# Leaving out TensorE's dummy products behind the warm-up, in a chunked attention with two feed-forward layers

**Profiler page.** One profiled execution on the slowest core, in us unless ns is written; L12 is line 12 of the kernel. 1 busy time (PEld: TensorE's weight loads), 2 busy tenths in 40 slices (PEclk: granted clock), 3 DMA queues, 4 the chain that ended last, 5 costly groups with the idle time before them and its releaser, 6 DMA issues.

```text
span 837.5 us, 12387 instructions
## 1 busy us (share of the span) xinstructions
PE 831.4 (99%) x5097; PEld 701.4 (84%) x5097; DVE 541.1 (65%) x922; ACT 355.1 (42%) x619; POOL 6.2 (1%) x10
## 2 busy tenths in 40 slices
PE   8999999999999999999999999999999999999998
PEld 7788888888998888888888888888888888888897
DVE  6756654335546343345558888877887778777886
ACT  4534342223323222333454545544464446444554
POOL 2000000000000000000000000000000000000000
PEclk9999999999999999999999999999999999999999
DMA  9432211001111100012220000100010001000100
GB/s 340 177 117 87 101 38 38 8 32 38 40 39 38 38 14 1 1 47 86 94 76 1 26 25 1 51 1 0 1 51 0 1 1 39 12 2 1 50 2 27
DMA packets 16985, 36.45 MB, mean 44 GB/s; under 512 B 1696, under 2 KB 7584, under 8 KB 16928
## 3 DMA queue, kind: packets, MB, share of 16 engines
q1 hardware_dynamic: 16928, 35.66, 12.4%
HBM read 30.93 MB, written 4.72 MB: 43 GB/s over the span
## 4 chain that ended last, share of the span: by engine, by line
PE 98%; DVE 1%; ACT 0%; issue 0%; DVEq 0%; ACTq 0%
PE sums L437 16%; PE sums L439 16%; PE sums L438 16%; PE pre L417 16%; PE pre L419 15%; PE pre L418 15%; PE pre L370 1%; PE pre L340 1%; PE pre L352 1%; PE pre L469 1%; DVE acts L724 0%; DVE row_max L721 0%; PE pre L390 0%; PE pre L384 0%; PE pre L385 0%; PE sums L370 0%
## 5 line engine op out<-in xcount | busy, mean ns | idle before, releaser
L437 PE MATMUL sums<-g_hi,down_hi 128*128 128x512 f32 (+1 forms) x636 | 236.1, 371 | 0.7 <-DVE g_lo L788 0.7
L439 PE MATMUL sums<-g_hi,down_lo 128*128 128x512 f32 (+1 forms) x636 | 234.4, 369 | 0.0
L438 PE MATMUL sums<-g_lo,down_hi 128*128 128x512 f32 (+1 forms) x636 | 234.4, 369 | 0.0
L417 PE MATMUL pre<-x_hi,up_hi 128*128 128x512 f32 (+1 forms) x632 | 233.7, 370 | 0.1
L419 PE MATMUL pre<-x_hi,up_lo 128*128 128x512 f32 (+1 forms) x632 | 232.4, 368 | 0.0
L418 PE MATMUL pre<-x_lo,up_hi 128*128 128x512 f32 (+1 forms) x632 | 232.3, 368 | 0.0
L775 DVE SCALAR_TENSOR_TENSOR area<-area,s_col 128x512 f32<-128x512 f32 (+1 forms) x80 | 56.0, 700 | 196.3 <-ACT area L581 196.0
L581 ACT ACTIVATE area<-pre 128x512 f32<-128x512 f32 (+1 forms) x80 | 44.3, 554 | 231.3 <-PE pre L419 229.5
L437 PEld LDWEIGHTS sums<-g_hi,down_hi 128*128 128x128 f32 x636 | 119.9, 188 | 21.4 <-DVE g_lo L788 0.9
L439 PEld LDWEIGHTS sums<-g_hi,down_lo 128*128 128x128 f32 x636 | 119.9, 188 | 20.1
L438 PEld LDWEIGHTS sums<-g_lo,down_hi 128*128 128x128 f32 x636 | 119.9, 189 | 19.5
(11 more groups left out here) (85 smaller groups left out, 560.0 us busy)
## 6 DMA issues: line engine op xcount, KB each, us to landing
area<-qk_dram SPq DMA_DIRECT2D x16, 512.0 KB, 3.8
area<-w_in_dram SPq DMA_DIRECT2D x12, 512.0 KB, 3.5
area<-w_out_dram SPq DMA_DIRECT2D x10, 512.0 KB, 3.4
out_dram<-acts SPq DMA_DIRECT2D x16, 256.0 KB, 2.4
area<-v_dram SPq DMA_DIRECT2D x15, 256.0 KB, 4.0
acts<-w_out_dram SPq DMA_DIRECT2D x6, 512.0 KB, 4.6
acts<-w_in_dram SPq DMA_DIRECT2D x4, 512.0 KB, 5.2
acts<-qk_dram SPq DMA_DIRECT2D x2, 512.0 KB, 5.2
```

The source lines that it names most:

```text
L417: nc.tensor.matmul(y, w_hi, xh, start=d == 0, stop=False)
L437: nc.tensor.matmul(y, w_hi, gh, start=f == 0, stop=False)
L438: nc.tensor.matmul(y, w_hi, gl, start=False, stop=False)
L439: last = nc.tensor.matmul(y, w_lo, gh, start=False, stop=f == KF - 1)
```

**Starting point.**

| what | value |
|---|---|
| median of 3 runs | 839.49 us (839.39 to 839.55) |
| the profiled execution: its time, its span | 839.34 us, 837.5 us |
| TensorE (PE) busy | 831.4 us, 99% |
| VectorE (DVE), ScalarE (ACT), GpSimd (POOL) busy | 65%, 42%, 1% |
| the chain that ended last, TensorE's share | 98% |
| PE busy from 0 to 25 us, and from 25 to 100 us | 22.79 us, 75.00 us |
| granted TensorE clock, mean of the span | 0.999 |

**Computes.**

```python
# q, k, v: 4 x 8 x 576 x 64;  w_in: 512 x 2048, w_out: 2048 x 512 (two sets)
scores = scale * np.matmul(q_c, k_c.transpose(0, 1, 2, 4, 3))   # per chunk of 64
scores = scores - np.max(scores, axis=-1, keepdims=True)
attn = np.exp(scores)
attn = attn / (np.sum(attn, axis=-1, keepdims=True) + 1e-09)
x = by_token(np.matmul(attn, v_c))                               # 2304 x 512

h = x @ moe_w_in                                                 # layer 1
r = np.maximum(h, 0.0)
x = (s * (r * r) + b) @ moe_w_out

h = x @ moe2_w_in                                                # layer 2
sp = np.where(h > 20.0, h, np.log1p(np.exp(np.minimum(h, 20.0))))
return (h * np.tanh(sp)) @ moe2_w_out
```

**Patch.** The 24 dummy products other than the nine of the warm-up are left out, and with them a wait of TensorE for the fourth centring, which stood before two of them. Nothing else is changed.

```diff
             pe.wait_ge(warm_zero, 1)
             hold_clock(WARM_UP)
             att_scores(0, 0)
-            hold_clock(2)
             att_scores(1, 1)
-            hold_clock(2)
             att_scores(2, 2)
-            hold_clock(14)
             pe.wait_ge(ident_done, 1)
             att_transpose(0, 0)
             att_scores(3, 3)
             att_values(0, 0)
             att_transpose(1, 1)
-
-            pe.wait_ge(centred, 4)
-            hold_clock(2)
             att_values(1, 1)
-            hold_clock(3)
             first_steps_hi(0, 0)
             first_steps_lo(0, 0)
             first_steps_hi(1, 0)
...
             first_steps_hi(0, 1)
             first_steps_hi(1, 1)
             att_transpose(2, 2)
-            hold_clock(1)
             att_transpose(3, 3)
             att_values(2, 2)
             first_steps_lo(0, 1)
```

**Effect.** The kernel needs nearly the same time, 0.19% more.

The changed kernel took 841.76 us (median of 12 runs, 839.50 to 842.10), the kernel before 839.42 us (12 runs): the medians are 2.3 us apart. The twelve times are not one heap: four lie at 839.50 to 839.82 us, eight at 841.58 to 842.10 us. So the means are only 1.7 us apart, and the ratio on record, 1.0019 with a 95% interval of 1.0012 to 1.0027, is lower than that of the medians, 1.0028. The profiled execution is of the upper group: 842.10 us, span 840.3 us, 2.8 us over the span of before.

A forecast was written before the change was run, and what follows sets the result against it. The prediction took TensorE to bound the kernel, with slack only in the first 25 us. Slower early rows and up products less the gain, 1.1 + 2.0 - 1.0 = 2.1 us, gave 841.5 us, range 838.4 to 843.5.

The forecast's parts named there:

- TensorE sets the end: Whole kernel: TensorE is busy 99% of the span and 98% of the chain of waits; only the first 25 us have slack.
- The gain, put at 1.0 us: Last five or six dummies, in front of ready real work: leaving them out returns 0.64, 0.1 and 0.25 us, at most about 1.0.
- The clock falls in the gaps: Without dummies TensorE stands from about 6.4 to 8.0 and 8.7 to 11.2 us, small products around; its clock was expected to fall.
- The price: Slow clock: up to 1.1 us more up to the first up product, 2.0 us if all ten up products are slow.
- one likeliest case: Early gaps: the clock falls, and the changed kernel loses 2.1 us together, taking 841.5 us.
- the forecast's sooner return: After the early gaps: a clock that comes back sooner leaves a loss of about 0 to 1 us.
- The way to not slower: Early gaps: real products interrupt the two gaps, the clock stays high, and the time is 838.5 us.

**Why the prediction was right.**

**The main cause.** Without the 18 early dummies (two, two and 14, around the second and third scores) TensorE works the early transpositions, scores and values and most of the first ten products of the up projection at half its clock. In the profiled execution, one of the slower group (eight of twelve runs, 841.58 to 842.10 us), the granted clock is 0.50 from 10.4 to 20.6 us. Against the kernel that kept those 18 and left out only the last six, whose span is 836.8 us and whose clock stayed at 1.00, the first up product comes 1.84 us later (17.04 against 15.20) and the ten up products to the next transposition take 4.06 instead of 2.41 us, 1.65 more. Together 3.49 us, and the spans differ by 3.5 (840.3 and 836.8). Less the 0.7 us that leaving out the last six gave, that is the 2.8 us between this execution and the kernel before; the medians are 2.3 us apart.

**TensorE sets the end, and only the first 25 us matter.** Right: whatever was lost or won there moved the end by the same amount, 2.78 us at the first product of the loop and 2.8 at the end of the span.

**The gain, put at 1.0 us.** The prediction gave 0.64 us to the three dummies in front of the first up product, 0.1 to the two ahead of them and 0.25 to the one between two transpositions. All six left out alone, with the wait, gave 0.76 us (838.67 against 839.43 us). The first two sums were right: the trace shows the transposition behind the up products 0.71 us sooner. The 0.25 was not there: the product of values behind came 0.71 us sooner too, and no more, since it waits for ScalarE's copy of the transposition before the dummy. A dummy on the busiest engine is not on the path when the engine waits behind it anyway.

**The clock falls in the gaps.** Right as to place and cause in the slower group: in its trace the clock fell at 10.4 us, after TensorE had stood from 6.9 to 8.2 us and from 8.9 on, with small products between, and with the 18 kept it did not fall. The prediction drew the two levels (1.2 and 2.4 GHz) from the pace of the dummies; 512-column products start 0.42 us apart at the one level and 0.23 us at the other. The Trainium skill, on the page "TensorE: Matmul & The Clock Gate", section "What's actually happening", says that the low level is the default and activity releases it; the traces agree: the nine dummies of the warm-up start out at the low level (3.25 us for nine, where later 14 took 2.73), and the clock came back at 20.6 us while up products ran without a pause.

**The price, put at 1.1 us for the rows up to the first up product and 2.0 us for the ten up products.** The rows up to the first up product cost 1.84 us in the profiled execution: five groups of small products stand nearly in a row there (transposition, scores, values, transposition, values), and each takes 1.1 us instead of 0.6 to 0.7. The up products cost 1.65, since the clock was back for the last two. The errors offset each other only in part: 1.84 + 1.65 - 0.7 = 2.8 us, where 1.1 + 2.0 - 1.0 = 2.1 was forecast. That the median, 841.76 us, came out within 0.3 us of the forecast 841.5 is luck in part: the profiled execution is the slowest of the twelve, and the median is that of two groups.

**One time or two.** The prediction named one likeliest case, and shared its chances almost evenly between within 0.2% (0.47) and slower (0.51); the measured ratio, 1.0019 (1.0028 by the medians), lies near that border. The chip gave two times: in 8 of the first 12 runs 841.6 to 842.1 us, in 4 of them 839.5 to 839.8. The faster group has the time of the forecast's sooner return (0 to 1 us lost), but in the one execution of it that was traced by another way: the clock was low from the start, rose only near 14.5 us and was high for all up products, so the first of them came at 16.32 us, 1.12 later than with the 18 kept, and the span was 838.0 us. In three other runs of that group the mean granted clock was 0.996, lower than in the traced one (0.999); they were not traced, so that group may hold more than one shape.

**The way to not slower, 838.5 us.** It named the right time for a clock that stays high: with all 18 early dummies kept it was 838.67 us. That real products alone hold the clock in the two gaps was not seen: none of the 21 timed runs of the changed kernel was under 839.50 us.

**Which dummies hold it.** Both parts of the 18: the 14 behind the third scores, and the four ahead of the second and third scores. With the 14 alone left out the kernel took 840.4 us in the median, 1.0 us more than before, and the clock fell at 10.8 us in the trace. With the four alone left out 5 of 10 runs stayed at 839.3 to 839.4 us and 4 rose to 840.7 to 841.0 (one, at 842.25 us with a mean granted clock of 1.000, is not explained). With the 14 put back into the changed kernel, but not the four, 4 of 11 runs stood at 838.4 to 838.9 us and 7 at 840.0 to 840.6 us: in the trace of a slower one, the clock fell at 7.8 us, and the 14 dummies at half pace, 3.65 us instead of 2.70, delayed the transposition from 11.15 to 12.64 us. With the last six in place the 14 cost less by their absence (1.0 us) than all 18 do without the six (3.1 us); in the trace the clock was back at 17.6 us instead of 20.6. Whether the six help it back is not shown.

**What to carry to other kernels.**

Judge filler work on an engine one piece at a time: ask of each whether real work with its operands ready stands behind it (then it costs its length), whether it fills a wait (then it is free as long as it ends ahead of the real work), and what the engine's clock does without it. Here the last six, five of them in front of real work, were worth leaving out (838.67 against 839.43 us) and the 18 in waits were worth 3.1 us, so the whole change lost 2.3. Filler that comes when the clock has fallen already can do harm: 14 dummies at half pace held real work up by 1.5 us. Where times stand in two groups, trace one run of each before giving them one cause.

**What was not expected of the hardware.**

- The granted clock in the profile does not show the low level at the start: it reads 1.00 in the first 4.6 us, where nine 384-column products take 3.25 us, and through 14 us of one execution whose rows up to there are all at half pace. The Trainium skill, on the page "TensorE: Matmul & The Clock Gate", section "Seeing it yourself", warns that clock events in a trace can be unreliable; here the reading is 1.00 up to the first fall that it shows, whatever the rows say. The length of rows of one kind is the safer reading.
- Behind the same warm-up of nine products the clock came up at different times: by 4.6 us in one execution (32 score products in 0.69 us from 4.54), shortly after 6.6 us in the profiled kernel before (two dummies in 1.01 us at 5.69, 32 score products in 0.79 us at 6.63), and not before 14 us in one execution of the changed kernel.
- A wait of much the same length and place did not always do the same. In one execution TensorE waited from 6.4 to 8.1 us and the clock fell at 7.8; in two others it waited 1.26 and 1.44 us up to the third scores, and the clock stayed up through them and the 14 dummies behind (2.70 us).
